# Rounded weight planes by casting transfers in place of ScalarE's copies

### Which function is being tuned?

```python
w = softmax(weight_gen)                       # (2, 4096, 8, 7)
out = einsum('bshk,bskhg->bshg', w, windows_of(x))   # x: (2, 4096, 192)
x = out.reshape(8192, 192)
h = x @ moe_w_in;  g = relu(h) ** 2;             x = g @ moe_w_out     # 192 -> 2048 -> 192
h = x @ moe2_w_in; g = h * sigmoid(1.702 * h);   x = g @ moe2_w_out
```

### Which lines change?

From piece 2 on, GpSimd starts a second transfer of each piece from HBM, straight into the high plane; the transfer casts float32 to float32r. It starts the cast of piece q once raw piece q-1 has landed. ScalarE rounds only pieces 0 and 1. VectorE waits for the raw piece and for the cast. The order of the low planes and the loads by SyncE stay.

```diff
+CAST_LANES = 6
+CAST_FROM = 2
...
+        def cast_piece(eng, q):
+            kind, layer, c0, n = pieces[q]
+            landed = cast_in[q % CAST_LANES]
+            cols = slice(c0, c0 + n)
+            if kind == "out":
+                src = w_outs[layer].rearrange("(c p) d -> p c d", p=P)[:, cols, :]
+                eng.dma_start(wout[layer][:, cols, 0:D], src).then_inc(landed, 16)
+                return
+            if kind == "in":
+                eng.dma_start(win[layer][:, W_HI, cols], w_ins[layer][0:P, cols]).then_inc(landed, 16)
+                return
+            rest_hi = win[layer][:, W_REST_HI, cols]
+            eng.dma_start(rest_hi[0:HALF], w_ins[layer][P:D, cols]).then_inc(landed, 16)
+            swapped = rest_hi[HALF:P].rearrange("p (j c n) -> p j c n", c=2, n=P)
+            src = w_ins[layer][P:D, cols].rearrange("p (j c n) -> p j c n", c=2, n=P)
+            for c in range(2):
+                eng.dma_start(swapped[:, :, c, :], src[:, :, 1 - c, :]).then_inc(landed, 16)
...
             pool.wait_ge(zeroed, 2)
+            for q in range(CAST_FROM, len(pieces)):
+                piece_arrived(pool, q - 1)
+                cast_piece(pool, q)
...
-                if s.what == "xT" and s.g == 0:
-                    for q in HI_AFTER_X:
-                        hi_piece(q)
...
-                    for q in HI_AFTER.get(s.n, ()):
-                        hi_piece(q)
...
-                    for q in pieces_after.get(p, ()):
-                        hi_piece(q)
...
             def lo_piece(q):
-                dve.wait_ge(piece_hi, q + 1)
+                if q < CAST_FROM:
+                    dve.wait_ge(piece_hi, q + 1)
+                else:
+                    piece_arrived(dve, q)
+                    piece_cast(dve, q)
                 split_piece_lo(q)
```

More of the change, by code:

```diff
@@ L185, in build @@
         piece_in = [sem(f"piece_in{k}") for k in range(6)]
+        cast_in = [sem(f"cast_in{k}") for k in range(CAST_LANES)]
         out_done = sem("out_done")
@@ L247, in build @@
         HI_BEFORE_X = (0, 1)
-        HI_AFTER_X = (2, 3, 4)
-        HI_AFTER = {0: (5,), 1: (6, 7), 2: (8,), 4: (9,), 5: (10,), 6: (11,), 7: (12,), 8: (13,), 9: (14,), 10: (15,)}
-        HI_IN_ROUND = {0: (16,), 2: (17,)}
         LO_BEFORE = {0: (2, 3, 4), 1: (5,), 2: (6, 7), 4: (8,), 7: (9, 10), 8: (11,), 9: (12,), 10: (13,), 11: (14,)}
@@ L295, in load_piece, with piece_cast @@
                 eng.dma_start(swapped[:, :, c, :], src[:, :, 1 - c, :]).then_inc(landed, 16)
+        def cast_piece(eng, q):
[15 more added lines that the diff above has]
+                eng.dma_start(swapped[:, :, c, :], src[:, :, 1 - c, :]).then_inc(landed, 16)
+        def piece_cast(eng, q):
+            so_far = sum(3 if pieces[r][0] == "rest" else 1
+                         for r in range(CAST_FROM, q + 1) if r % CAST_LANES == q % CAST_LANES)
+            eng.wait_ge(cast_in[q % CAST_LANES], 16 * so_far)
         def split_piece_hi(q):
@@ L651, in _, with in_round @@
                         exps(1)
-                    for q in HI_AFTER.get(s.n, ()):
-                        hi_piece(q)
-            def in_round(i, steps, pieces_after):
+            def in_round(i, steps):
                 for p, s in enumerate(steps):
@@ L663, in in_round @@
                         act.wait_ge(table_in, i + 1)
-                    for q in pieces_after.get(p, ()):
-                        hi_piece(q)
-            in_round(0, first_round(), HI_IN_ROUND)
+            in_round(0, first_round())
             with act.Fori(1, ROUNDS) as i:
-                in_round(i, a_round(i), {})
+                in_round(i, a_round(i))
             def last_weights(part):
```

### What does the profiler show before the change?

The page is one execution under the profiler, slowest core; times in us unless marked ns, Lnnn a source line. Parts: engine busy times, 40 slices in busy tenths (PEclk is TensorE's granted clock), DMA queues, the critical chain, the costliest instruction groups (busy, mean ns, idle before and its releaser), DMA issues.

```text
span 1122.6 us, 25698 instructions
## 1 busy us (share of the span) xinstructions
PE 1117.2 (100%) x9995; PEld 931.2 (83%) x9995; DVE 720.3 (64%) x879; ACT 675.5 (60%) x747; POOL 2.9 (0%) x9
## 2 busy tenths in 40 slices
PE   8999999999999999999999999999999999999999
PEld 7988888888888888888888888888888888888888
DVE  7885684846758467584665947658475684845433
ACT  8865655656565555665556565565664656656574
POOL 1000000000000000000000000000000000000000
PEclk9999999999999999999999999999999999999999
DMA  6410101010010100101001010010101101000001
GB/s 201 150 64 20 42 8 45 14 49 14 6 43 14 49 14 9 43 12 49 14 11 43 9 49 14 13 44 7 48 14 26 35 6 46 14 14 15 1 5 27
DMA packets 79233, 36.49 MB, mean 33 GB/s; under 512 B 58156, under 2 KB 75948, under 8 KB 79080
## 3 DMA queue, kind: packets, MB, share of 16 engines
q1 hardware_dynamic: 78458, 35.45, 11.7%
q10 hardware_dynamic: 750, 0.70, 0.2%
HBM read 24.30 MB, written 6.29 MB: 27 GB/s over the span
## 4 chain that ended last, share of the span: by engine, by line
PE 98%; DVE 1%; ACT 0%; DMA 0%; issue 0%; DVEq 0%; ACTq 0%; SPq 0%
PE hidden L1038 40%; PE acc L1049 20%; PE acc L1057 20%; PE acc L1053 10%; PE hidden L1042 5%; PE acc L1124 1%; PE hidden L1113 1%; PE acc L971 0%; DMA probs<-weight_gen 0%; PE acc L1199 0%; DVE gate L331 0%; PE acc L1168 0%; PE hidden L1117 0%; DVE term L331 0%; ACT win L304 0%
## 5 line engine op out<-in xcount | busy, mean ns | idle before, releaser
L1038 PE MATMUL hidden<-xin,win 64*128 64x512 f32 x3968 | 683.2, 386 | 0.4 <-DVE wout L320 0.4
L1049 PE MATMUL acc<-g_hi,wout 64*128 64x512 f32 x1984 | 528.9, 386 | 0.0
L1038 PEld LDWEIGHTS hidden<-xin,win 64*128 64x128 f32 x3968 | 462.4, 184 | 77.5 <-DVE wout L320 0.8
L748 DVE TENSOR_TENSOR g_lo<-gate,g_hi 128x1024 fp32r<-128x1024 f32 x255 | 312.3, 1225 | 231.6 <-ACT g_hi L569 226.5
L1049 PEld LDWEIGHTS acc<-g_hi,wout 64*128 64x128 f32 x1984 | 365.0, 184 | 38.6
L1053 PE MATMUL acc<-g_lo,wout 64*128 64x512 f32 x992 | 304.2, 386 | 0.0
L1057 PE MATMUL acc<-g_lo,wout 64*128 64x512 f32 x992 | 304.2, 386 | 0.0
L1057 PE MATMUL acc<-g_hi,wout 64*128 64x512 f32 x992 | 303.9, 386 | 0.0
L552 ACT ACTIVATE first<-hidden 128x1024 f32<-128x1024 f32 x128 | 131.4, 1027 | 199.8 <-PE hidden L1038 199.7
L565 ACT ACTIVATE gate<-hidden 128x1024 f32<-128x1024 f32 x128 | 131.2, 1025 | 187.1 <-PE hidden L1038 174.8
L1053 PEld LDWEIGHTS acc<-g_lo,wout 64*128 64x128 f32 x992 | 182.5, 184 | 19.6 <-DVE g_lo L748 0.3
(11 more groups left out here) (115 smaller groups left out, 433.6 us busy)
## 6 DMA issues: line engine op xcount, KB each, us to landing
window<-x SPq DMA_DIRECT2D x14, 960.0 KB, 4.7
out<-work SPq DMA_DIRECT2D x360, 16.0 KB, 1.4
raw<-term SPq DMA_DIRECT2D x336, 16.0 KB, 1.8
work<-moe_w_out SPq DMA_DIRECT2D x8, 384.0 KB, 3.8
probs<-weight_gen SPq DMA_DIRECT2D x1, 1568.0 KB, 8.6
work<-moe_w_in SPq DMA_DIRECT2D x3, 512.0 KB, 4.6
work<-moe_w_in SPq DMA_DIRECT2D x5, 256.0 KB, 4.7
work<-moe_w_in SPq DMA_DIRECT2D x7, 128.0 KB, 3.9
```

The costliest lines, as they stand in the source:

```text
L748: nc.vector.tensor_tensor(g_lo[:, s.k, :], gate[:, s.k, :], g_hi[:, s.k, :], ALU.subtract).then_inc(g_ready, 1)
L1038: return nc.tensor.matmul(hidden[:, s.k, chunk, :], w[rows, wi, odd if place else even], xt[rows, xi, :], start=start, stop=stop)
L1049: return nc.tensor.matmul(acc[b.acc][:, 0, :], wo[rows, 2 * b.j + c, wcols], g_hi[rows, b.k, c * N:(c + 1) * N], start=start, stop=False)
```

### How fast was the old version?

| what | value |
|---|---|
| median of 3 runs | 1124.14 us (1124.14 to 1124.41) |
| the profiled execution's own time | 1124.35 us |
| its span in the trace | 1122.6 us |
| TensorE busy | 1117.2 us |
| VectorE busy | 720.3 us |
| ScalarE busy | 675.5 us |
| GpSimd busy | 2.9 us |
| HBM read, written | 24.30 MB, 6.29 MB |

### Did it help?

| what | before | changed |
|---|---|---|
| median | 1124.26 us (6 runs, 1124.14 to 1124.41) | 1131.73 us (6 runs, 1129.82 to 1136.34) |
| the profiled execution's own time | 1124.35 us | 1134.60 us |
| its span in the trace | 1122.6 us | 1132.8 us |
| TensorE busy | 1117.2 us | 1121.0 us |
| ScalarE busy | 675.5 us | 662.9 us |

The changed kernel is slower by 7.5 us. Its runs scatter over 6.5 us, those of before over 0.3 us.

A forecast was written before the change was run, and what follows sets the result against it. TensorE was taken to set the time, busy 1117.2 of 1122.6 us. One unrecovered delay gave 1124.1 + 2.5 = 1126.6 us, range 1123.8 to 1131; chances: faster 0.04, within 0.2% 0.44, slower 0.52.

The forecast's parts named there:

- nothing can be gained: TensorE's waits at 18.02 us (0.42 us) and before the low product at 20.46 us (0.29 us): at most about 0.7 us back.
- the first stall: Casts of pieces 2 to 4: piece 4's high plane lands at 18 to 19.5 us, not 16.8; TensorE loses 2 to 3 us once.
- later casts have room: Casts after piece 4: DMA share falls to 0.25, piece 5 is wanted only at 21 us; no further loss counted.
- the sum: Whole kernel: 1124.1 + 2.5 = 1126.6 us, the delay paid once and not recovered.
- a slower descriptor path: GpSimd's transfers: a slower path would repeat the delay at pieces 5 to 8; no chance of its own given.

### Why was the prediction right on the direction and wrong on the size?

**The main cause.** The second read of the weights from HBM, 6.82 MB more, most of it in the first 50 us, fills the DMA engines when the kernel's own raw pieces are due. Everything on them lands late, the casts and the raw pieces. With all waits of the change kept and the casts cut to a quarter of the bytes (ScalarE rounding the rest) the kernel took 1126.7 us, 2.3 us over the kernel before instead of 7.5: 5.2 us went with the bytes. With the casts of only pieces 2 to 9 sent to planes that nobody reads yet, and ScalarE rounding every piece as before, it still took 1130.4 us, 6.0 us over, and in its trace a raw piece issued at the same time as before landed after up to 11.9 us instead of 4.3.

**Right: nothing can be gained.** The prediction gave at most 0.7 us back, because TensorE waits for almost nothing after the start. (0.29 us of that was a wait of a weight load while a matmul was under way; TensorE is busy for all of the 10 us from 20 us, so 0.42 us was the whole of it.) ScalarE lost 12.6 us of work (675.5 to 662.9 us busy), and the end did not come earlier by it in any run.

**Right: the first stall.** The prediction said that the casts of pieces 2 to 4 land 2 to 3 us late, piece 4's at 18 to 19.5 us, and that TensorE loses 2 to 3 us once and never gets them back. With these three alone cast, VectorE took up piece 4 at 18.8 us in the trace and the kernel was 2.4 us slower. In the full change piece 4 was taken up at 21.7 us: there the casts of pieces 5 and 6 were under way on the same engines. That the time went up was forecast at a chance of 0.52, hardly more than even.

**Wrong: "later casts have room".** This is the step that failed. The prediction argued from a DMA share that falls to 0.25 between 14 and 18 us, and put the later casts at nothing; they cost 4.6 us. Two things were missed:
- The quiet stretch is short. In the kernel before the DMA is at 0.94 and 272 GB/s again from 18 to 22 us, for raw pieces 6 to 9. The casts of pieces 4 to 6 were still under way then, and the raw loads met them: the DMA share rose to 1.75 (several packets per engine at once) while the rate fell from 325 to 241 GB/s.
- A delay is handed on. Raw piece 6 is loaded only when piece 2's low plane is done (19.0 instead of 16.3 us), lands at 28 us, and the casts of pieces 7 and 8 begin only then; VectorE stood 4.5 and 1.9 us for them. But the loss does not need this link. With pieces 2 to 4 alone cast, raw piece 6 was issued 1.5 us late and VectorE waited for no later transfer. With casts from piece 5 on it was issued as early as before, and VectorE still stood 3.3 us for the cast of piece 7.

Casting from piece 5 on, with pieces 2 to 4 left to ScalarE, took 1129.1 us: 4.6 us that the sum did not have (3.9 to 7.9 by its interval). With the 2.4 us of the early pieces that is 7.0 of the 7.5 us.

**The prediction's remark on a slower descriptor path** was half right (it had the delay repeat at pieces 5 to 8; VectorE waited again at 7 and 8, not at 5 and 6), and for another reason. Starting the casts of pieces 7 to 9 about 10 us earlier gave 1130.9 us: the wait moved to raw pieces 6 and 7. So neither the moment of issue nor the order of the waits is what costs most. With a quarter of the bytes 2.3 us are left, and VectorE still waits 2.0 us for the cast of piece 2 and 2.6 us for that of piece 7. Whether that is the way through GpSimd or the remaining traffic was not separated.

**One set of engines.** The Trainium skill, page "DMA: Bandwidth & Descriptors", section "Issuing engines are not separate DMA queues", says that transfers started by different engines run on the same 16 DMA engines and interleave. This case fits it: with the casts sent to planes that nobody reads yet, raw loads of SyncE's queue that had landed after 3.3 to 4.3 us took up to 11.9 us.

**What stays open.** How the later 4.6 us divide between late raw pieces and late casts: casts of pieces 5 to 9 into planes that nobody reads yet cost 1.6 us (1126.0 us), but traffic grows with the casts behind it, so the rest is not a pure wait. Cutting the casts to a quarter also cut their packets (2688 instead of 7040), so bytes and packets are not told apart.

The clock's part was not run alone. After TensorE's idle stretch the granted clock was 0.50 from 22 to 26 us (the 1.2 GHz level), and in this trace its busy time is 3.8 us longer. The chain that ended last runs through DMA there, so at most a part of this counts; one of the six runs, the fastest at 1129.8 us, had a mean clock of 1.0 and was still 5.6 us slower than before. All the runs bear on it. In every kernel with executions of both kinds, all those with a mean clock below 1.0 were slower than all those at 1.0: 1130.6 to 1136.3 against 1129.8 us in the full change, 1128.8 to 1132.9 against 1126.7 us with casts from piece 5 on. With a quarter of the bytes only one of eleven runs was below 1.0. So a part of the 5.2 us that went with the bytes, and of the 3.0 us between the 1.6 and the 4.6 us above, goes together with the low clock. In the two traces that have it, it follows waits of TensorE of 2.6 us (full change) and 5.3 us (casts of pieces 2 to 9 into unused planes). Such waits cost time by themselves, so what the clock alone costs stays open.

### What carries over to other kernels?

Before work of an engine is replaced by a second transfer, lay its bytes over the DMA's rate for every stretch in which the kernel loads, not only for the first: a transfer that lands late can be one that the change did not touch. Taking work from an engine that nothing waits for returns nothing, even 12.6 us of it, while a stall of the engine that sets the end is not made up later. A loop of load, split and slot reuse can pass a delay on to the next load, but how far is seen only by a run: here the early pieces alone cost 2.4 us, and VectorE then waited for no later transfer.

### What did the runs show of the hardware?

The time from issue to the first packet, from the packet records and counted from the start of the issue: the first cast of the changed kernel was issued at 11.60 us and its first packet moves at 14.03 us, 2.4 us later, with a DMA share of 1.04 in between. For a cast issued at 61.92 us it is 63.40 us, 1.5 us later, at a share of 0.78. A raw load that SyncE issued at 16.32 us in the kernel before, with no packet under way, moved its first packet at 17.61 us, 1.3 us later. The three differ in queue and in load, so they do not tell which of the two makes the difference. The Trainium skill, page "Advanced Engine Details and Errata", section "DGE: Hardware vs Software", gives about 1 us to the first byte for transfers that GpSimd issues. The measured 1.5 and 2.4 us, counted from the start of the issue, are longer.

The end of a transfer can trail far behind its bulk. From the packet records of the changed kernel, packets of GpSimd's queue by size that started in each us:

```
us   512 B  768 B  2048 B  4096 B
14       0      0     121       0
15     189     25      58       0
16      51    295       1       0
17       0    160      12      56
18      16     11       0      79
19      76     16       0      40
20     286      5       0       7
21     118      0       0       3
22       0      0       0       3
23       0      0       0       4
24      18      0       0       0
25      14      0       0       0
```

Of the 192 rows of 4096 bytes (pieces 5 and 6) 175 start before 20 us, the last ones one at a time up to 24 us. Why they trail was not tried.
